# Slots of 64 rows on four column tiles in the expert feed-forward stage

### What does this kernel compute?

```python
B, S, D, E, F = (4, 576, 512, 8, 1024)
def _moe2_ref(x, w_gate, w_local, w1, w2):
    logits = np.einsum('bsd,de->bse', x, w_gate)
    local_gate = 1.0 / (1.0 + np.exp(-np.einsum('bsd,de->bse', x, w_local).squeeze(-1)))
    for b in range(B):
        prev_e = -1
        for s in range(S):
            fresh_e = int(np.argmax(logits[b, s]))
            if s == 0 or local_gate[b, s] < 0.5:
                e = fresh_e
            else:
                e = prev_e if prev_e >= 0 else fresh_e
            prev_e = e
            ...
            h = np.maximum(x[b, s] @ w1[e], 0.0)
            out[b, s] = p[e] * (h @ w2[e])
```

### What was edited?

A slot now has 64 rows. The rows are gathered in pieces of 128 columns, so that 32x32 block transposes on VectorE turn them; the 32 rows of each half slot are the stationary operand, and w1 is the moving one, in strips of 256 columns on four column tiles of 32 columns. The output is made in the same way, two row halves by two column halves on four tiles. w1 and w2 are both copied to fixed places for every slot. Turned rows, hidden values, turned hidden values and the output row block have one place each, the last slot's w2, turned hidden values and output bank are places of their own. The routing uses two column tiles in place of four, with up to 43 slots. The order of VectorE's work puts the eviction of the output first. In the diff below, removed lines of the long blocks are left out.

```diff
-SLOTS = (B * S + EF * (P - 1)) // P
+SLOT, UNIT = 64, 32
+PIECES_X = P // UNIT
+SLOTS = (B * S + EF * (SLOT - 1)) // SLOT
 NBUF = 3
 LT = B * NT
-HALF = F // 2
+NF = F // P
+DW = D // 2
 XBUF = 4
-RING = XBUF * ((SLOTS + 1) // XBUF + 1)
-TPW = (B * S) // P
+TPW = (B * S) // SLOT
...
-        low_hot = carve(stage_b, 0, LT, P)
-        token_hot = carve(stage_b, LT * P, LT, SLOTS + 1)
-        prob_hot = carve(stage_b, LT * (P + SLOTS + 1), LT, SLOTS)
-        reach = carve(stage_b, LT * (P + 2 * SLOTS + 1), LT, SLOTS + 1)
+        low_hot = carve(stage_b, 0, LT, SLOT)
+        token_hot = carve(stage_b, LT * SLOT, LT, SLOTS + 1)
+        prob_hot = carve(stage_b, LT * (SLOT + SLOTS + 1), LT, SLOTS)
+        reach = carve(stage_b, LT * (SLOT + 2 * SLOTS + 1), LT, SLOTS + 1)
...
-        x_slot = raw_all[:, 0:D]
-        w1_fix = carve(stage_b, 0, NC, F)
-        hidT = raw_all[:, D:D + F]
-        y_ring = [raw_all[:, (1 + i) * D + F:(2 + i) * D + F] for i in range(2)]
-        y_all = raw_all[:, D + F:3 * D + F].rearrange("x (i d) -> x i d", i=2)
-        x_all = heads_out[:, 0:XBUF * D].rearrange("x (i d) -> x i d", i=XBUF)
-
-        ring = sb("ring", [1, 4, RING], I32)
-        xT = pt[0]
+        fold_piece = carve(pt[1], 0, 2, PIECES_X, UNIT)
+        fold_half = [carve(pt[1], (2 + i) * P, 2, 2, UNIT) for i in range(2)]
+        w1_fix = carve(raw_all, 0, NC, F)
+        w2_fix = carve(stage_b, 0, NF, D)
+        x_all = carve(qT[0], 0, XBUF, 2 * P)
+        x_slot = qT[1][:, 0:2 * P]
+        xT = [qT[1][:, (1 + i) * 2 * P:(2 + i) * 2 * P] for i in range(2)]
+        hid = kT[0][:, 0:2 * F // PIECES_X]
+        hidT = kT[1][:, 0:2 * F // PIECES_X]
+        hidT_last = pr[0][:, 0:2 * F // PIECES_X]
+        w2_last = raw_all[:, 0:NF * D].rearrange("x (c d) -> x c d", c=NF)
+        y_slot, y_last = sm[0][:, 0:DW], sm[0][:, DW:2 * DW]
...
-        FOLD = 4
+        p_moved = sem("p_moved")
+        out_stored = sem("out_stored")
+        FOLD = 2
         FW = P // FOLD
-        HOT = 2 * FOLD
+        HOT = 8
...
             pool.wait_ge(row_ready, 1)
+            pieces_of_rows = xs.rearrange("n (c d) -> (n c) d", c=PIECES_X)
             def gather(s):
                 if s >= 2:
...
+                    pool.wait_ge(x_gathered, 32 * (s - 1))
                 if s >= XBUF:
                     pool.wait_ge(x_copied, s - XBUF + 1)
...
+                for u in range(2):
+                    pool.indirect_dma_start(out=x_all[:, s % XBUF, u * P:(u + 1) * P], out_offset=None, in_=pieces_of_rows,
+                                            in_offset=bass.IndirectOffsetOnAxis(ap=idx[:, s, u:u + 1], axis=0)
+                                            ).then_inc(x_first if s == 0 else x_gathered, 16)
+            halves = out.rearrange("b s (h d) -> (b s h) d", h=2)
             for s in range(XBUF):
                 gather(s)
             for s in range(SLOTS):
...
+                if s + XBUF < SLOTS:
                     gather(s + XBUF)
                 if s == 0:
                     pool.wait_ge(index_ready, 1)
                 pool.wait_ge(ff_moved, s + 1)
...
+                pool.indirect_dma_start(out=halves, out_offset=bass.IndirectOffsetOnAxis(ap=idx_out[:, s:s + 1], axis=0),
+                                        in_=y_slot if s + 1 < SLOTS else y_last, in_offset=None,
+                                        bounds_check=2 * B * S - 1, oob_is_err=False).then_inc(out_stored, 16)
+            pool.wait_ge(x_first, 32)
+            pool.wait_ge(x_gathered, 32 * (SLOTS - 1))
+            pool.wait_ge(out_stored, 16 * SLOTS)
...
-                last = pe.matmul(ps[7][g * FW:g * FW + SLOTS + 1, 0:P], token_hot[:, t, :], low_hot[:, t, :],
+                last = pe.matmul(ps[7][g * FW:g * FW + SLOTS + 1, 0:SLOT], token_hot[:, t, :], low_hot[:, t, :],
                                  start=(r == 0), stop=(t + FOLD >= LT))
             last.then_inc(route_product, 1)
             turn_over(pe, ps[0], 1)
             pe.wait_ge(fold_moved, 1)
-            pe.matmul(ps[2][:, 0:SLOTS + 1], fold[0], fold_sel[:, :], start=True, stop=True).then_inc(route_product, 1)
-            turn_wide(2, 0)
+            for u in range(2):
+                last = pe.matmul(ps[2][:, u * SLOTS:(u + 1) * SLOTS], fold_piece[:, u].rearrange("x c l -> x (c l)"),
+                                 fold_diff[:, :], start=True, stop=True)
+            last.then_inc(route_product, 1)
...
+            def hidden(s, w):
+                if isinstance(s, int):
+                    pe.wait_ge(ffw_first, PIECES * 16)
+                pe.wait_ge(xT_moved, s + 1)
+                if w is w1_fix:
+                    pe.wait_ge(h_moved, s)
+                x = xT[0 if w is w1_fix else 1]
                 for c in range(NC):
...
+                    if w is w1_fix and c % 2 == 0:
+                        pe.wait_ge(w1_fixed[c // 2], s)
+                    by_piece = w[:, c, :].rearrange("x (b j l) -> x j b l", b=NF, j=PIECES_X)
+                    for u in range(2):
+                        for j in range(PIECES_X):
+                            last = pe.matmul(ps[u][j * UNIT:(j + 1) * UNIT, 0:F // PIECES_X].rearrange("x (b l) -> x b l", b=NF),
+                                             x[:, (u * NC + c) * UNIT:(u * NC + c + 1) * UNIT], by_piece[:, j],
+                                             start=(c == 0), stop=(c == NC - 1))
+                    if c % 2 == 1:
+                        last.then_inc(h_done[c // 2], 1)
+            def output(s, w, last_one=False):
+                if w is w2_fix:
                     pe.wait_ge(ff_moved, s)
...
+                x, y = (hidT_last, ps[6]) if last_one else (hidT, ps[5])
+                pe.wait_ge(hidT_moved, s + 1)
+                for n in range(NF):
+                    if w is not w2_first and n % 4 == 0:
+                        pe.wait_ge(w2_fixed[n // 4], s)
+                    for u in range(2):
+                        for h in range(2):
+                            j = 2 * u + h
+                            last = pe.matmul(y[j * UNIT:(j + 1) * UNIT, 0:DW],
+                                             x[:, (u * NF + n) * UNIT:(u * NF + n + 1) * UNIT],
+                                             w[:, n, h * DW:(h + 1) * DW], start=(n == 0), stop=(n == NF - 1))
+                    if n == 3:
+                        last.then_inc(ff_half, 1)
+                last.then_inc(ff_done, 1)
+            hidden(0, w1_sb[:, 0, :].rearrange("x (c f) -> x c f", c=NC))
+            hidden(1, w1_fix)
+            w2_first = w2_sb[:, 0].rearrange("x a (c d) -> x (a c) d", d=D)
+            output(0, w2_first)
+            hidden(2, w1_fix)
+            output(1, w2_fix)
             pe.wait_ge(table_ready, 1)
             used = slots_used(pe)
             with pe.Fori(NBUF, used) as s:
...
+                hidden(s, w1_fix)
+                output(s - 1, w2_fix)
+            output(last_slot(pe), w2_last, True)
...
+        def buffer_of(eng, s):
+            return eng.value_load(tab_i[0:1, 0, bass.ds(s, 1)], min_val=0, max_val=NBUF - 1)
+        def fix_w1(copy, buf, half):
+            copy(w1_fix[:, 2 * half:2 * half + 2, :],
+                 w1_sb[:, bass.ds(buf, 1), :].rearrange("p o (c f) -> p (o c) f", c=NC)[
+                     :, 2 * half:2 * half + 2, :]).then_inc(w1_fixed[half], 1)
+        def fix_w2(copy, buf, half, to=None):
+            copy((to or w2_fix)[:, 4 * half:4 * half + 4, :].rearrange("p c d -> p (c d)"),
+                 w2_sb[:, bass.ds(buf, 1), half, :].rearrange("p o n -> p (o n)")).then_inc(w2_fixed[half], 1)
...
+            def over_pieces(i, n):
+                return ps[7 - i][:, 0:SLOT].rearrange("x (u l) -> x u l", u=2).unsqueeze(2).broadcast_to([P, 2, n, UNIT])
+            act.wait_ge(route_product, 5)
+            nc.scalar.copy(fold_piece, over_pieces(0, PIECES_X)).then_inc(fold_moved, 1)
+            nc.scalar.copy(fold_half[0], over_pieces(0, 2)).then_inc(fold_moved, 1)
+            act.wait_ge(route_product, 8)
+            nc.scalar.copy(fold_half[1], over_pieces(1, 2)).then_inc(fold_moved, 1)
...
             def copy_x(s):
                 if isinstance(s, int):
                     x = x_all[:, s % XBUF]
                 else:
...
+                    x = x_all[:, bass.ds(s % XBUF, 1)].rearrange("x o d -> x (o d)")
+                act.wait_ge(x_gathered, 32 * s)
+                act.wait_ge(xT_moved, s)
                 nc.scalar.copy(x_slot, x).then_inc(x_copied, 1)
...
+            def relu(s):
+                act.wait_ge(h_done[1], s + 1)
+                if not (isinstance(s, int) and s == 0):
+                    act.wait_ge(hidT_moved, s)
+                nc.scalar.activation(hid.rearrange("x (u f) -> x u f", u=2),
+                                     bank[0][:, :].rearrange("x (u f) -> x u f", u=2)[:, :, 0:F // PIECES_X],
+                                     ACT.Relu).then_inc(h_moved, 1)
+            act.wait_ge(xT_moved, 1)
```

(205 more changed lines are left out.)

224 lines of the change are left out of this document (80 added, 144 removed).

### Where does the old version spend its time?

One profiled execution on the slowest core, in us unless ns is written; L12 is line 12 of the kernel. 1 busy time (PEld: TensorE's weight loads), 2 busy tenths in 40 slices (PEclk: granted clock), 3 DMA queues, 4 the chain that ended last, 5 costly groups with the idle time before them and its releaser, 6 DMA issues.

```text
span 694.3 us, 15450 instructions
## 1 busy us (share of the span) xinstructions
PE 682.3 (98%) x5169; PEld 507.5 (73%) x5170; DVE 303.3 (44%) x915; ACT 285.6 (41%) x865; POOL 98.8 (14%) x140
## 2 busy tenths in 40 slices
PE   9999999999999999999989999999999999999997
PEld 7988867787777777775647777767777677776774
DVE  5845997178943898236476111211112111121111
ACT  4844796258853688325512222232222322223220
POOL 3410001000100001000033111221112111121113
PEclk9999999999999999999999999999999999999999
DMA  8794128232362114100153161710612760001001
GB/s 181 164 223 111 41 58 224 59 69 61 92 186 66 35 28 138 59 0 33 39 218 114 41 240 52 265 60 30 242 46 74 271 248 30 31 30 53 31 30 39
DMA packets 86787, 69.59 MB, mean 100 GB/s; under 512 B 69166, under 2 KB 69694, under 8 KB 86736
## 3 DMA queue, kind: packets, MB, share of 16 engines
q1 hardware_dynamic: 79136, 44.73, 22.9%
q0 software_dynamic: 7600, 24.19, 10.5%
HBM read 118.12 MB, written 11.27 MB: 186 GB/s over the span
## 4 chain that ended last, share of the span: by engine, by line
PE 97%; DVE 2%; issue 1%; DMA 1%; POOL 0%; ACT 0%; DVEq 0%; POOLq 0%
PE bank L1337 23%; PE bank L1348 22%; PE bank L826 9%; PE bank L822 5%; PE bank L747 5%; PE bank L920 5%; PE bank L905 4%; PE bank L787 4%; PE bank L876 4%; PE bank L847 3%; PE bank L760 3%; PE bank L718 2%; PE bank L725 2%; PE bank L1320 1%; PE bank L714 1%; PE bank L852 1%
## 5 line engine op out<-in xcount | busy, mean ns | idle before, releaser
L1337 PEld LDWEIGHTS bank<-pt,stage_b 128*128 128x128 f32 x1344 | 155.0, 192 | 10.0 <-issue 10.0
L1348 PE MATMUL bank<-w_all,raw_all 128*128 x352 | 158.2, 592 | 0.0
L1337 PE MATMUL bank<-pt,stage_b 128*128 128x128 f32 x1344 | 156.9, 275 | 0.0
L1818 ACT ACTIVATE raw_all<-bank 128x512 f32<-128x512 f32 x44 | 26.3, 597 | 213.6 <-PE bank L1337 213.6
L1348 PEld LDWEIGHTS bank<-w_all,raw_all 128*128 128x128 f32 x352 | 63.6, 191 | 63.6 <-issue 63.6
L2417 DVE TENSOR_SCALAR raw_all<-bank,p_slot 128x512 f32 x21 | 15.8, 751 | 208.6 <-PE bank L1348 208.6
L639 POOL DMA_INDIRECT out_dram<-raw_all,idx_out x25 | 37.6, 1505 | 246.5 <-DVE raw_all L2417 229.6
L826 PE MATMUL bank<-stage_b,w_all 128*128 128x288 f32 x256 | 68.5, 413 | 0.1
L1527 ACT ACTIVATE pr<-sm,negmax_a 96x80 f32<-96x80 f32 (+1 forms) x168 | 59.7, 359 | 0.7 <-DVE negmax_a L1870 0.6
L826 PEld LDWEIGHTS bank<-stage_b,w_all 128*128 128x128 f32 x256 | 46.4, 190 | 12.3 <-issue 1.0
L1516 ACT COPY w_sb<-bank 128x256 f32<-128x256 f32 (+5 forms) x93 | 38.0, 422 | 26.0 <-PE bank L876 24.5
(11 more groups left out here) (231 smaller groups left out, 883.5 us busy)
## 6 DMA issues: line engine op xcount, KB each, us to landing
w_sb<-in_moe_w_dram SPq DMA_DIRECT2D x19, 2048.0 KB
w_all<-in_moe_w_dram SPq DMA_DIRECT2D x19, 2048.0 KB
w_sb<-in_moe_w_dram POOLq DMA_DIRECT2D x12, 512.0 KB, 5.0
w_all<-in_moe_w_dram POOLq DMA_DIRECT2D x12, 512.0 KB, 4.6
mixture_rows<-y_sb SPq DMA_DIRECT2D x16, 256.0 KB, 2.1
raw_all<-in_q_dram SPq DMA_DIRECT2D x28, 144.0 KB
raw_all<-in_k_dram SPq DMA_DIRECT2D x28, 144.0 KB
v_dil<-in_v_dram SPq DMA_DIRECT2D x42, 80.0 KB, 3.5
```

The source lines that it names most:

```text
L1337: last = pe.matmul(ps[half][:, f * P:(f + 1) * P], w1_sb[:, 0, c * F + at:c * F + at + P] if buf is None else w1_fix[:, c, at:at + P], xT[ ...
L1348: last = pe.matmul(ps[5], hidT[:, half * HALF + n * P:half * HALF + (n + 1) * P], w2_sb[:, bass.ds(buf, 1), half, n * D:(n + 1) * D].rearr ...
```

### How long did it take before?

| | |
|---|---|
| median of three runs | 695.61 us |
| span of the profiled execution | 694.3 us |
| that execution's stretch of the feed-forward loop with TensorE always busy | 505 to 650 us, and on to the end of the output |
| PE busy | 682.3 us (98%) |
| DVE, ACT, POOL busy | 303.3, 285.6, 98.8 us |
| granted TensorE clock, 505 to 650 us | 1.00 |
| DVE, ACT, POOL busy in 550 to 600 us | 9.93, 13.85, 10.60 us |

### What was expected?

TensorE's matmuls alone were taken to bound the feed-forward stage: 318 us for 22 slots becomes 280 us for 40. Sum: 695.6 - 38 + 3 for bubbles and gathers, about 660 us, range 645 to 683.

### Faster or slower?

The kernel now needs 3.8% less time.

The changed kernel takes 668.83 us (median of four runs, 667.71 to 669.38) against 695.43 us before: ratio 0.9617 (95% interval 0.9602 to 0.9631), 26.6 us less. The profiled executions span 667.5 and 694.3 us.

The account below looks back on a forecast made before the run.

Parts of the forecast that it names:

- I expect close to four [column tiles at a time], 55 ns.: Feed-forward matmuls on TensorE: four column tiles overlap almost fully, 55 ns an instruction of 256 columns, 7.0 us a slot.
- The rival of 787 us: Feed-forward matmuls: column tiles hold only 40 ns per 128 columns, 10.2 us a slot, kernel about 787 us; slower 0.09.
- I estimate 40 slots.: Feed-forward stage: about half of eight experts lose half a slot, leaving 40 slots of 64 rows (38 to 42).
- the term for the slots: Feed-forward stage on TensorE: 40 slots at 7.0 us, 280 us in place of 318, so 38 us go.
- the bounds 38 to 42: Range given for the count of 64-row slots in the feed-forward stage, around the estimate of 40.
- For bubbles I add 3 us.: Feed-forward stage: 3 us added for bubbles in the first slots and between engines, and longer gathers before the first slot.
- VectorE and ScalarE fit.: Each slot: weight copies, transposes, evictions and ReLU keep them 4 and 5 us busy in 7.0, with single buffers.
- A longer pair of gathers before the first slot: Ahead of the feed-forward stage: a longer pair of gathers, counted within the 3 us added for bubbles.

### Why was the prediction right, and where its terms were off?

The forecast was 660 us (645 to 683), faster; measured were 668.83. Both direction and mechanism held: in the feed-forward stage TensorE never waits for long, before and after, and its blocks set the end. The main cause of the measured 26.6 us is fewer void places: with slots of 64 rows the eight experts need 41 slots where 22 of 128 rows are 44. With the slots padded to 44 and the rest of the change kept, the kernel took 686.46 us against 668.83: 17.6 of the 26.6 us are void rows no longer computed. (Three slots are worth 20.7 us on TensorE; the padded kernel's profile had 3.0 us less of gaps.) The other 9 us are the turning that left TensorE and the cheaper hidden layer, less the new gaps; this split is read from the traces, no run took the turning alone.

The stage on TensorE went from 319.7 to 292.8 us. What makes it up:

| | us |
|---|---|
| three slots of 64 rows fewer, 6.91 us each | -20.7 |
| turning moved to VectorE, 22 x 0.44 us | -9.7 |
| hidden layer for 128 rows 7.14 to 6.91 us, output 6.88 to 6.91, 22 times | -4.5 |
| turning and a filler ahead of the first slot (369.65 to 371.17 us) | -1.5 |
| idle and slow stretches of the new pipeline | +9.7 |
| sum | -26.7 |

Point by point:

- "I expect close to four [column tiles at a time], 55 ns." It is 54 ns an instruction, 6.91 us a slot against 7.0 forecast. The evidence for it was thinner than it reads: the last 24 routing instructions of 128 columns on four tiles took 33 ns each with start and end, and at that rate a slot would cost 8.4 us and the kernel about 718, slower than before. That the long run would come to four at a time was an expectation, and it held. The starts of those 24 in the trace of before would have settled it: groups of four, within 0.02 us of each other, and after the first group one every 0.109 us, so 27 ns an instruction, where the full array takes 112. This is what the whole sum hung on: with the hidden layer's matmuls ordered tile by tile, so that two instead of four were at work, the kernel took 815.15 us, 120 us slower than before the change. The rival of 787 us, tiles that overlap less because streams or weight loads clash, did not come about in the order chosen.
- "I estimate 40 slots." There are 41, so 6.9 us more. With the better price of a slot the term for the slots is 283 us against 280. It is the count of rows for each expert that decides, which the profile of before shows only as a sum (22 slots); an average had to stand in for it, the bounds 38 to 42 are worth 28 us, and that it came within one slot is in part luck.
- "For bubbles I add 3 us." This is the term that was mis-sized: 9.7 us, and they stand in two places. First slots, 5.3 us: the ReLU of slot 0 stood on ScalarE behind a copy that waits for the third gather, TensorE was idle for 3.4 us, and the layer after it took 5.14 in place of 3.45 us at a granted clock of 0.67. With that ReLU first the idle time was 1.6 us, the clock stayed at 1.00 and the layer took 3.45 us. Behind evictions, 3.9 us by the starts of the blocks: the one place for scaled output is free only when the store has landed, and beside a weight load a store took 7.1 to 7.5 us from issue to landing, more than a slot's 6.91. With two places in turn none of these gaps was in the trace (667.31 us, a gain not clear of noise); but the 2.8 us of them beside the weight load were also absent with one place and padded slots, so that part changes from run to run, and only the gap behind the first store follows the number of places, where the rest of the kernel is the same. The prediction named single buffers and early slots as risks but gave them no sum by walking the order of each engine; it did not ask how long a store takes while weights load, though in the profile of before the slowest store already took 7.2 us to land.
- "VectorE and ScalarE fit." They do: between 402 and 442 us VectorE is 22.4 and ScalarE 26.9 of 40 us busy, a little less than the 4 and 5 us in 7 forecast, and outside the first slots neither holds TensorE up with work of its own.
- "A longer pair of gathers before the first slot" was to fit into the same 3 us. With the longer routing and the turn on VectorE it costs 2.1 us by itself: from the scan that opens the routing to TensorE's first instruction of the stage were 16.9 us, are 19.0, and in the profiles of the six variants that were run 18.9 to 19.2. The starts, 369.7 and 369.5 us, hide it, since the profile after reached that scan 2.2 us earlier, with a granted clock of 1.00 between 347 and 352 us against 0.66.

By these profiles, the 8.8 us between forecast and measurement are 3.1 for the slots (one more, each cheaper), 6.7 for the bubbles, 2.1 for routing and gathers and 0.6 for rounding; on the other side stand 1.5 for the turning and filler ahead of the first slot, which went away and were not in the sum, and 2.2 for the earlier start of the routing, which is luck of the profiled executions. That forecast and measurement are so near is in part because these offset each other.

### What carries over to other kernels?

Where work is padded to a tile's size, count the padding first: half the slot size is worth as much as the void rows it frees, provided that the smaller matmul costs its share, and matmuls of 32 stationary columns do so only if neighbours in the queue stand on different column tiles. A stage that gets twice as many steps of half the length turns every single buffer into a question: compare a DMA's landing time under load, not its time on a quiet queue, with the new step. And look at the first steps by themselves, engine by engine: one wait in the wrong order there cost 3.5 us here.

### What did the runs show of the hardware?

- Four column tiles run at full rate: four instructions of 256 columns start within 0.05 us and the next four 0.216 us after them, 54 ns each against 215 for the full array's. The Trainium skill, "TensorE: Matmul & The Clock Gate", section "Measured speedup vs the span model", has 2.38x for a pack of three column tiles; here, in long runs on four, it is 4.0x.
- Starts do not follow the program from one tile to another. In the kernel with the hidden layer ordered tile by tile, three output matmuls that stand later in the program start beside each of the last hidden ones (578.33 to 578.97 us). The same page of the Trainium skill, section "The mechanism", has matmuls in strict order of the program; by that rule neighbours on one tile would hold up all that follows and the hidden layer would take close to four times 3.45 us. It took 7.15: the measurement decides. With only two tiles in turn it took 3.60.
- The clock after an idle stretch: after 3.4 us without a matmul the granted clock was 0.67 over the next block, a mixture of the levels 1.2 and 2.4 GHz, and the block was 1.7 us longer; after 1.6 us it stayed at 1.00. The other profiles agree: with 3.4 to 3.7 us of idle time there (padded slots, two output places in both forms) the block behind it lost 1.4, 2.9 and 1.4 us, and with 0.9 and 2.5 us (hidden layer ordered tile by tile, and by pairs of tiles) the clock stayed at 1.00. What the same idle time costs differs from run to run.
- A transpose of 128x512 in blocks of 32x32 on VectorE took 0.70 us and one of 128x256 0.44 us, off TensorE's path, where the turn of one slot of 128 rows had cost TensorE 0.44 us.
